# A third operand set, a second output place and another order of evictions, inversions and splits in a fused attention and feed-forward kernel

## The chip, the cores and the metric

One Trainium2 chip, one of its cores. The metric is the device time of one execution in microseconds; less is better. TensorE (PE) multiplies, VectorE (DVE), ScalarE (ACT) and GpSimd (POOL) do the rest, SyncE (SP) issues most transfers.

## The reference

Three blocks, for 4 batches, 8 heads, 576 positions, head size 64, width 512, all in float32:

```python
scores = scale * q @ k.T                       # per head
cum = cumsum(maximum(s, 0)); bias = -(cum[:, None] - cum[None, :])
attn = softmax(where(causal, -1e9, scores + minimum(bias, 0)))
x = attn @ v                                   # heads side by side: 576 x 512
h = maximum(x @ w_in, 0)                       # 512 -> 1024
c = cw[0]*h[t-1] + cw[1]*h[t] + cw[2]*h[t+1]   # along the sequence
x = (h * sigmoid(c)) @ w_out                   # 1024 -> 512
u = x + (x.T @ U @ V).T                        # mixes positions, rank 32
out = u + maximum(u @ w_ch1, 0) @ w_ch2        # 512 -> 2048 -> 512
```

## The kernel before

Everything is kept to about float32 precision with operands split into a high part (float32r) and a low part, so that each product of the feed-forward part is three matmuls (lines 1188 to 1192), and ACT writes the high part and DVE the low part of each operand. Widths of 576 are cut into two halves of 288.

**Heads.** Head n = 8a + h of batch a is worked in five steps g = 0 to 4 (`ATT_STEPS`). PE (line 1173): scores of chunks 0 and 1 at g 0, chunk 2 at g 1, chunk 3 at g 2; values (probabilities times v) one step behind; and the maximum scores of the *next* head, in three rounds, whose maxima DVE takes from PSUM (line 899); at g 3 PE turns the maxima into a row (line 1129). ACT (line 713) copies that row into `qc` (688), takes the exponentials (694), evicts the finished head from PSUM (703: its sums of exponentials, into `sums`; 706: its 64 output rows, into `x_raw`), and prepares keys and queries of head h + 2: `kb`, `qb` (673, 681). From n = 10 on ACT also writes the copies `kc`, `qc` (672, 680); for n below 10 DVE does (869, 871). DVE then subtracts for the low halves of `kb` and `qb` (878, 886). There are two sets of `kb`, `qb` and `qc`, so preparation of head n waits for the scores of n - 2 (670), and one output place in PSUM (`O0`), so values of a head wait for the eviction of the one before (1163).

**Pairs.** POOL gathers the sums of both heads of a pair over partitions (634), DVE inverts them (907), POOL stores them to memory (638) and loads them back spread over 64 partitions each (646), DVE multiplies (913), ACT and DVE split the pair into `x_hl` (711, 917). POOL's list is one queue in order: gather, gather, store (waits for the inversion), spread (waits for the store and for the multiplication of the pair before), next pair.

**Order.** Batch 0's heads run alone, beside them six weight blocks are loaded and split (793, 1019). Then bodies a = 1 to 3 (line 420) run batch a's 40 attention steps, and after each step the items that `PLAN[a]` (from `spread`, line 323, which deals items over steps by costs written by hand) puts there: `wi` and `wo` (the two products round the convolution), `gated`, `turn` (transposes), `rank`, `mix`, `split`, `up` and `down`. Body 1 leaves its first six steps without items; the first `wi` is at step (1, 1), `turn` runs from (4, 1) to (4, 4), `mix` from (5, 2) to (6, 2), the last `wi` of batch 0 at (3, 1). In bodies 2 and 3 step (0, 0) holds four `up` halves, the first `wi` follows at (0, 2), `turn` lies in (3, 0) to (4, 0), `mix` in (4, 2) to (5, 4). Step (7, 4) of bodies 1, 2, 3 holds four, three and three `down` halves. After the bodies `END` runs the rest without attention: eight `up` halves, then the first `wi` of batch 3. An item's PSUM bank is 6 or 7 by its half (in END also 4 or 5), and PE waits until the item before it in that bank is evicted (1199). Each engine follows the same lists in program order and waits on semaphores.

**The convolution** on DVE is three passes over 128 x 576: middle tap (956), left (958), right (961); ACT takes tanh (746), DVE gates (968), ACT and DVE split (752, 973). Weights of later blocks are made in body 1 and 2 in the same way (793, 1019).

Which step does what is in a few tables (lines 436 to 441), and the first product of an item waits for its operands tile by tile (1222).

## Time and profile before

| | us |
|---|---|
| median of 3 runs | 909.75 (909.56 to 910.51) |
| the profiled execution | 910.62 |
| its span, first to last instruction | 908.8 |
| PE busy (matmuls) | 861.6 |
| DVE busy | 468.5 |
| ACT busy | 372.5 |
| POOL busy | 50.6 |

The span is what the trace covers; the profiled execution's time is 1.8 us longer. Matmuls are pipelined and their ends are modelled, so PE that is shown busy may still be waiting in part. A timeline row begins with the start in us from the span's start and the duration; the brackets at its end say how long the engine had been idle and what released it.

### The profile page before, as it was taken

The page shows a single profiled execution, that of the slowest core. Times are in us where ns is not written, and L with a number is a line of the kernel's source. Part 1 is how long each engine was busy: PE and PEld are TensorE (multiplying, and loading weights), DVE is VectorE, ACT ScalarE, POOL GpSimd, SP SyncE. Part 2 cuts the span into 40 slices and gives each one's busy share as a digit, 9 for nine tenths or more (in the row PEclk, how much of TensorE's full clock was granted, in tenths as well). Part 3 has the DMA queues.
Part 4 walks back from the last instruction along what each step waited for, and adds up shares of the span by engine and source line. Part 5 has one row for each costly group of instructions (what it writes and reads, how often), then busy time and mean ns, then how long its engine had stood idle before and what let it go on. Part 6 is the DMA issues. An engine that isn't in the chain of part 4 may idle for free.

```text
span 908.8 us, 15655 instructions
## 1 busy us (share of the span) xinstructions
PE 861.6 (95%) x6184; PEld 809.2 (89%) x6184; DVE 468.5 (52%) x984; ACT 372.5 (41%) x709; POOL 50.6 (6%) x105
## 2 busy tenths in 40 slices
PE   4888898989999999999999999999999999999998
PEld 3666888879998999889998999988999999999998
DVE  6788694464445934555344871455323761442222
ACT  2777675554425634544332653444221431221110
POOL 3021000000000000000000000000000000000000
PEclk9999998989999999999999999999999999999999
DMA  7686945636663557336545454435444444274441
GB/s 162 164 228 157 305 141 189 222 73 199 214 209 104 188 167 259 127 106 212 180 152 177 129 172 145 134 100 184 146 145 169 141 174 150 94 240 182 150 175 53
DMA packets 64396, 150.36 MB, mean 165 GB/s; under 512 B 30026, under 2 KB 44362, under 8 KB 51780
## 3 DMA queue, kind: packets, MB, share of 16 engines
q1 hardware_dynamic: 61252, 144.50, 49.4%
q0 software_dynamic: 3072, 4.87, 2.1%
q8 instruction: 49, 0.80, 0.4%
q14 instruction: 23, 0.19, 0.1%
HBM read 119.15 MB, written 30.11 MB: 164 GB/s over the span
## 4 chain that ended last, share of the span: by engine, by line
PE 66%; DVE 13%; issue 10%; ACT 5%; DMA 4%; POOL 1%; SPq 1%; DVEq 0%; ACTq 0%; POOLq 0%
PE psum L1190 18%; PE psum L1192 18%; PE psum L1191 17%; PE psum L1169 5%; DVE work L958 2%; DVE psum L899 2%; PE psum L1116 2%; DVE work L961 2%; DMA few_scratch<-few 2%; PE psum L1148 2%; PE psum L1146 2%; DMA spread_out<-few_scratch 2%; DVE work L956 1%; ACT work L746 1%; DVE ybuf L973 1%
## 5 line engine op out<-in xcount | busy, mean ns | idle before, releaser
L1190 PE MATMUL psum<-r_hl,ring 128*128 128x288 f32 x512 | 153.6, 300 | 3.2 <-DVE r_hl L1001 1.7
L1190 PE MATMUL psum<-uu_hl,ring 128*128 128x288 f32 x512 | 153.2, 299 | 1.5 <-DVE r_hl L1001 1.5
L1192 PE MATMUL psum<-r_hl,ring 128*128 128x288 f32 x512 | 151.2, 295 | 0.0
L1191 PE MATMUL psum<-r_hl,ring 128*128 128x288 f32 x512 | 151.1, 295 | 0.0
L1192 PE MATMUL psum<-uu_hl,ring 128*128 128x288 f32 x512 | 151.0, 295 | 0.0
L1191 PE MATMUL psum<-uu_hl,ring 128*128 128x288 f32 x512 | 150.9, 295 | 0.0
L783 ACT ACTIVATE r_hl<-psum 128x288 fp32r<-128x288 f32 x128 | 52.5, 411 | 188.1 <-PE psum L1192 188.0
L1001 DVE SCALAR_TENSOR_TENSOR r_hl<-psum,r_hl 128x288 fp32r<-128x288 f32 x128 | 58.5, 458 | 134.7 <-ACT r_hl L783 134.6
L1169 PE MATMUL psum<-probs,va 128*65 128x320 f32 (+4 forms) x448 | 109.6, 364 | 6.5 <-ACT probs L694 6.3
L899 DVE CUSTOM_DVE_ANT_0 psum<-psum,key_late 128x512 f32<-128x512 f32 (+4 forms) x160 | 84.9, 564 | 57.1 <-PE psum L1116 56.8
L1190 PEld LDWEIGHTS psum<-r_hl,ring 128*128 128x128 f32 x512 | 96.6, 189 | 5.5 <-DVE u_acc L1013 2.7
L694 ACT ACTIVATE probs<-psum 128x320 f32<-128x320 f32 (+2 forms) x128 | 61.3, 501 | 92.6 <-PE psum L1153 59.8
L1190 PEld LDWEIGHTS psum<-uu_hl,ring 128*128 128x128 f32 x512 | 96.4, 188 | 2.2 <-DVE r_hl L1001 2.2
L1191 PEld LDWEIGHTS psum<-r_hl,ring 128*128 128x128 f32 x512 | 96.6, 189 | 0.3
L1191 PEld LDWEIGHTS psum<-uu_hl,ring 128*128 128x128 f32 x512 | 96.4, 188 | 0.1
L1192 PEld LDWEIGHTS psum<-r_hl,ring 128*128 128x128 f32 x512 | 96.4, 188 | 0.0
L1192 PEld LDWEIGHTS psum<-uu_hl,ring 128*128 128x128 f32 x512 | 96.2, 188 | 0.0
L1013 DVE TENSOR_TENSOR u_acc<-psum,u_acc 128x288 f32<-128x288 f32 x96 | 43.7, 456 | 98.5 <-PE psum L1192 98.4
L1190 PE MATMUL psum<-x_hl,ring 128*128 128x288 f32 x256 | 77.2, 302 | 5.6 <-DVE x_hl L917 4.8
L1146 PE MATMUL psum<-qb,kb 128*128 128x320 f32 (+4 forms) x224 | 79.2, 371 | 1.2 <-ACT qc L688 0.9
L1190 PE MATMUL psum<-ybuf,ring 128*128 128x288 f32 x256 | 77.5, 303 | 0.7 <-DVE u_acc L1013 0.7
L1191 PE MATMUL psum<-ybuf,ring 128*128 128x288 f32 x256 | 76.6, 299 | 0.0
(101 smaller groups left out, 1626.6 us busy)
## 6 DMA issues: line engine op xcount, KB each, us to landing
ring<-w_scratch SPq DMA_DIRECT2D x74, 1024.0 KB, 4.9
w_scratch<-ring SPq DMA_DIRECT2D x24, 1024.0 KB, 6.1
kq_raw<-in_kq_t SPq DMA_DIRECT2D x64, 288.0 KB, 5.0
stage<-in_w_ch SPq DMA_DIRECT2D x16, 512.0 KB, 4.7
spread_out<-few_scratch POOLq DMA_DIRECT2D x32, 144.0 KB, 3.2
out_t<-u_acc SPq DMA_DIRECT2D x16, 288.0 KB, 3.7
va<-in_v SPq DMA_DIRECT2D x32, 128.0 KB, 2.8
stage<-in_w_out SPq DMA_DIRECT2D x4, 512.0 KB, 6.5
```

The source lines that it names most:

```text
L694: act.activation(probs[:, c % 2, 0:WIDTH[c]], psum[:, c % 2, 0:WIDTH[c]], ACT.Exp).then_inc(exps.sem, 1)
L783: act.activation(r_hl[0][:, f, cols(half)], half_at("up", b, unit, f, half), ACT.Relu).then_inc(rh.sem, 1)
L899: dve.tensor_tensor_reduce(psf[:, at:at + width], psf[:, at:at + width], key_late[:, S - width:S], 1.0, LEAST, ALU.add, ALU.max, row_max[: ...
L958: dve.scalar_tensor_tensor(out=conv[i], in0=hid[:, i, 0:S], scalar=cw[:, 0, f:f + 1], in1=conv[i], op0=ALU.mult, op1=ALU.add).then_inc(cv. ...
L961: dve.scalar_tensor_tensor(out=conv[i], in0=hid[:, i, 2:S + 2], scalar=cw[:, 2, f:f + 1], in1=conv[i], op0=ALU.mult, op1=ALU.add).then_inc ...
L1001: dve.scalar_tensor_tensor(out=r_hl[1][:, f, cols(half)], in0=half_at("up", b, unit, f, half), scalar=0.0, in1=r_hl[0][:, f, cols(half)].b ...
L1013: dve.tensor_tensor(u_acc[:, d, cols(half)], half_at("down", b, unit, d, half), so_far[:, d, cols(half)], ALU.add)\
L1146: pe.matmul(o, kb[i][:, k0:k0 + P], qb[i][:, i0:i1], start=(x == 0), stop=False, skip_group_check=True)
L1169: mm = pe.matmul(psf[0:D + 1, O0 + i0:O0 + i1], va[i][:, t, 0:D + 1], probs[:, c % 2, at:at + w], start=first, stop=True, skip_group_check ...
L1190: pe.matmul(o, hi, m_hi, start=start, stop=False)
L1191: pe.matmul(o, hi, m_lo, start=False, stop=False)
L1192: return pe.matmul(o, lo, m_hi, start=False, stop=stop)
```

## The change

* Operands: a third set of `kb`, `qb` and `qc` for heads of batch 0, laid into `r_hl`, which is free until the first `up`. Preparation of head h + 2 moves from step 3 to step 1 (on DVE to step 2) for h below 6; heads 8 and 9 stay at step 3 with two sets.
* Output: even heads of batch 0 have a second place in PSUM, four banks on. Their eviction moves to step 0 of the next head, behind its first exponentials (head 7's stays at step 4).
* Even heads everywhere are evicted with their sums in one ACT instruction into `x_raw` (65 rows, with a column that adds the epsilon to row 64 alone). The sums of an even head thus lie in the row that the odd head's output takes: the odd eviction, and POOL's gather of the odd head, wait until the even head's gather has landed.
* In bodies, evictions of heads at whose last step a `turn`, `rank` or `mix` stands (heads 4 and 5 of body 1, heads 3, 4 and 5 of bodies 2 and 3) go behind that step's items.
* Inversions: the last pair's inversion of batches 1 to 3 moves to step (7, 4), ahead of the next body's step (0, 0) or of END; its normalisation in bodies 2 and 3 from (0, 1) to (0, 0), its split from (0, 2) to (0, 1). In batch 0 the others move from step 3 to 4.
* Batch 0's pairs 0 and 1 are split in step (0, 0) of body 1, not in heads 5 and 7. Pair 1's normalisation in bodies moves from (5, 3) to (6, 1), its split from (6, 0) to (7, 0).
* The weights' split beside batch 0 moves to step 3 on both engines (from 1 on ACT and 2 on DVE).
* For batch 0 the middle tap is an ACT copy with a scale per partition.
* The first `wi`, `wo` and `up` of a batch run all tiles but the last of both halves, then the last tile of each.

```diff
+        def nth_pair(n):
+            return n % 3 if n < H else n % 2
+        def pair_before(n):
+            return max(n - 3, -2) if n < H else n - 2
...
         qc = [sb(f"qc{i}", [KROWS, S], F32R) for i in range(2)]
+        kb, qb, qc = kb + [r_hl[0][:, 0, :]], qb + [r_hl[0][:, 1, :]], qc + [r_hl[0][0:KROWS, 2, :]]
...
+        def out_at(n):
+            return O0 + 4 * BANK * (n < H and n % 2 == 0)
...
         END = order(B - 1, second(B - 2, UNITS // 2, UNITS)) + flat(second(B - 1, 0, UNITS))
-        END_INVERT, END_NORMALISE, END_SPLIT = 2, 5, {0: NPAIR - 2, 6: NPAIR - 1}
+        END_NORMALISE, END_SPLIT = 5, {0: NPAIR - 2, 6: NPAIR - 1}
...
-        X_SPLIT = [{(5, 0): 0, (7, 0): 1}, {(4, 0): 0, (6, 0): 1}]
-        X_SPLIT_LAST = [{}, {(0, 2): (NPAIR - 2,), (1, 0): (NPAIR - 1,)}, {(0, 0): (NPAIR - 2,), (0, 2): (NPAIR - 1,)}]
-        NORMALISE = [(4, 6), (3, 5, 7)]
-        INVERT_LAST = [(0, 1), (0, 0)]
-        NORMALISE_LAST = [(0, 4), (0, 1)]
+        EVICT_LATE = {(a, h) for a in PLAN for h in range(H - 1)
+                      if any(x[0] in ("turn", "rank", "mix") for x in PLAN[a][GROUPS * h + GROUPS - 1])}
+        X_SPLIT = {(4, 0): 0, (7, 0): 1}
+        X_SPLIT_LAST = [{}, {(0, 0): (0, 1), (0, 3): (NPAIR - 2,), (1, 0): (NPAIR - 1,)}, {(0, 0): (NPAIR - 2,), (0, 1): (NPAIR - 1,)}]
+        NORMALISE = [{(4, 2): 0, (6, 2): 1}, {(3, 3): 0, (6, 1): 1, (7, 3): 2}]
+        NORMALISE_LAST = [(0, 4), (0, 0)]
...
+                pool.wait_ge(s_zero, 1)
+                pool.memset(eps_col[:, :], 0.0).then_inc(s_eps, 1)
+                pool.wait_ge(s_eps, 1)
+                pool.memset(eps_col[D:D + 1, :], EPS).then_inc(s_eps, 1)
...
-                    pool.wait_ge(evict.sem, evict.value(a * H + h, 1))
-                    row = sums[D * (1 - x):D * (1 - x) + 1, h // 2 % 2, :]
+                    n, m = a * H + h, a * NPAIR + h // 2
+                    if x:
+                        pool.wait_ge(few_in.sem, few_in.value(m, 16))
+                    pool.wait_ge(evict.sem, evict.value(n, 1) if x else evict.value(n))
+                    row = sums[0:1, h // 2 % 2, :] if x else x_raw[D:D + 1, h // 2, :]
                     pool.dma_start(few[0][x * D:(x + 1) * D, :], row).then_inc(few_in.sem, 16)
...
-                    mm_s.wait(act, n - 2)
+                    mm_s.wait(act, pair_before(n))
...
                 def evict_head(a, h):
                     n, m = a * H + h, a * NPAIR + h // 2
-                    o, sm = D * (h % 2), D * (1 - h % 2)
+                    out = out_at(n)
                     mm_pv.wait(act, n)
+                    if h % 2 == 0:
+                        xl_done.wait(act, m - NPAIR)
+                        act.activation(x_raw[0:D + 1, h // 2, :], psf[0:D + 1, out:out + S], ACT.Identity, bias=eps_col[0:D + 1, :])\
+                           .then_inc(evict.sem, 2)
+                        return
                     if m >= 2:
                         few_in.wait(act, m - 2)
-                    act.activation(sums[sm:sm + 1, h // 2 % 2, :], psf[D:D + 1, O0:O0 + S], ACT.Identity, bias=EPS)\
+                    act.activation(sums[0:1, h // 2 % 2, :], psf[D:D + 1, out:out + S], ACT.Identity, bias=EPS)\
                        .then_inc(evict.sem, 1)
-                    xl_done.wait(act, m - NPAIR)
-                    act.activation(x_raw[o:o + D, h // 2, :], psf[0:D, O0:O0 + S], ACT.Copy).then_inc(evict.sem, 1)
+                    few_in.wait(act, m, 16)
+                    act.activation(x_raw[D:2 * D, h // 2, :], psf[0:D, out:out + S], ACT.Copy).then_inc(evict.sem, 1)
...
                 def attention_step(a, h, g):
                     if g == TURN[a > 0]:
                         max_to_row(a, h + 1)
-                    if g == 3 and not a:
-                        prepare_keys(a, h + 2)
-                        prepare_queries(a, h + 2)
-                    if g == 4:
+                    if g == 4 and (a or h == H - 1) and (a, h) not in EVICT_LATE:
                         evict_head(a, h)
                     for c in {0: (0, 1), 1: (2,), 2: (3,)}.get(g, ()):
                         exponentials(a, h, c)
-                    if (h, g) in X_SPLIT[a > 0]:
-                        x_high(a, X_SPLIT[a > 0][h, g])
+                    if g == 0 and h and not a:
+                        evict_head(a, h - 1)
+                    if g == (1 if h < H - 2 else 3) and not a:
+                        prepare_keys(a, h + 2)
+                        prepare_queries(a, h + 2)
+                    if a and (h, g) in X_SPLIT:
+                        x_high(a, X_SPLIT[h, g])
                     for pair in X_SPLIT_LAST[min(a, 2)].get((h, g), ()):
                         x_high(a - 1, pair)
...
+                    if g == 4 and (a, h) in EVICT_LATE:
+                        evict_head(a, h)
...
+                def middle_tap(b, f):
+                    m = b * FT + f
+                    relu.wait(act, b, 2 * f + 2)
+                    yl_done.wait(act, m - 2)
+                    act.activation(conv[f % 2], hid[:, f % 2, 1:S + 1], ACT.Copy, scale=cw[:, 1, f:f + 1]).then_inc(cv.sem, 1)
...
                     if kind == "wi":
                         hidden(b, i, half)
+                        if half and not b:
+                            middle_tap(b, i)
                         if i and not half:
                             gate(b, i - 1)
...
                     attention_step(0, h, g)
-                    if g == 1 and h in WEIGHTS_HEADS:
+                    if g == 3 and h in WEIGHTS_HEADS:
                         weights_high(MADE[WEIGHTS_HEADS.index(h)])
                 act.wait_ge(s_hid, 1)
+                act.wait_ge(cw_in, 48)
...
-                    if g == 3 and not a:
+                    if g == (2 if h < H - 2 else 3) and not a:
                         highs(a, h + 2)
                         key_low(a, h + 2)
                         query_low(a, h + 2)
-                    if g == 3 and h in (2, 4, 6):
+                    if a and (h, g) in X_SPLIT:
+                        x_low(a, X_SPLIT[h, g])
+                    if g == 4 - (a > 0) and h in (2, 4, 6):
                         invert_few(a, h // 2 - 1)
-                    if g == 2 + (a > 0) and h in NORMALISE[a > 0]:
-                        normalise_few(a, NORMALISE[a > 0].index(h))
+                    if (h, g) in NORMALISE[a > 0]:
+                        normalise_few(a, NORMALISE[a > 0][h, g])
                     if g == 2 and a:
                         key_low(a, h + 2)
                     if g == 3 and a:
                         query_low(a, h + 2)
+                    if (a, h, g) == (1, 0, 2):
+                        normalise_few(0, NPAIR - 2)
                     if (a, h, g) == (1, 0, 1):
-                        normalise_few(0, NPAIR - 2)
-                    if a and (h, g) == INVERT_LAST[a > 1]:
-                        invert_few(a - 1, NPAIR - 1)
+                        invert_few(0, NPAIR - 1)
+                    if a and (h, g) == (H - 1, 4):
+                        invert_few(a, NPAIR - 1)
                     if a and (h, g) == NORMALISE_LAST[a > 1]:
                         normalise_few(a - 1, NPAIR - 1)
...
-                    dve.tensor_scalar(conv[i], hid[:, i, 1:S + 1], cw[:, 1, f:f + 1], None, ALU.mult).then_inc(cv.sem, 1)
+                    if b:
+                        dve.tensor_scalar(conv[i], hid[:, i, 1:S + 1], cw[:, 1, f:f + 1], None, ALU.mult).then_inc(cv.sem, 1)
...
-                    if g == 2 and h in WEIGHTS_HEADS:
+                    if g == 3 and h in WEIGHTS_HEADS:
                         weights_low(MADE[WEIGHTS_HEADS.index(h)])
...
                 for x, item in enumerate(END):
-                    if x == END_INVERT:
-                        invert_few(B - 1, NPAIR - 1)
...
-                        evict.wait(pe, n - 1)
+                        evict.wait(pe, max(n - 2, -1) if n < H else n - 1)
+                    out = out_at(n)
...
+                def first_products(item, tiles, m_hi, m_lo, ready):
+                    if item[-1] == 0:
+                        other = (*item[:-1], 1)
+                        products(item, tiles, m_hi, m_lo, ready, range(tiles - 1))
+                        if BEFORE[other]:
+                            evicted(BEFORE[other])
+                        products(other, tiles, m_hi, m_lo, None, range(tiles - 1))
+                    return products(item, tiles, m_hi, m_lo, ready, range(tiles - 1, tiles))
...
                 def wi(item):
                     _, b, _, f, half = item
                     x_ready = lambda k: xl_done.wait(pe, b * NPAIR + k)
-                    products(item, KT, *x_hl, x_ready if f == 0 and half == 0 else None).then_inc(mm_wi.sem, 1)
+                    (products(item, KT, *x_hl) if f else first_products(item, KT, *x_hl, x_ready)).then_inc(mm_wi.sem, 1)
```

Left out of the diff: that `kb`, `qb`, `qc` are indexed by `nth_pair(n)` wherever they were by n modulo 2, and `out_at(n)` in place of `O0` in the values and the evictions; that `wo` and `up` call `first_products` as `wi` does; a memset of the third `qc`'s constant rows.

## Rows read from the trace of the kernel before

**Rows 1.** The page: busy time of each engine, share of the span.

```profile
PE 861.6 (95%) x6184; PEld 809.2 (89%) x6184; DVE 468.5 (52%) x984; ACT 372.5 (41%) x709; POOL 50.6 (6%) x105
```

**Rows 2.** Busy us (x instructions) by stretch: PE, PEld, DVE, ACT, POOL; PEclk, DMA, GB/s.

```profile
50.00:70.00 20.00, 16.92 (x100) 12.54 (x100) 17.26 (x43) 15.20 (x27) 3.72 (x7) 1.00 0.82 230
104.00:124.00 20.00, 19.51 (x142) 17.88 (x141) 17.78 (x33) 14.59 (x28) 0.52 (x1) 1.00 0.59 187
134.00:140.80 6.80, 3.92 (x28) 3.03 (x27) 6.73 (x17) 4.87 (x8) 0.00 (x0) 0.90 0.76 273
140.80:147.60 6.80, 6.80 (x35) 6.64 (x34) 3.18 (x5) 2.22 (x5) 0.00 (x0) 0.59 0.39 157
150.00:176.00 26.00, 25.98 (x192) 24.82 (x191) 7.94 (x13) 10.64 (x20) 0.00 (x0) 1.00 0.67 224
192.00:198.80 6.80, 5.26 (x28) 3.78 (x26) 5.88 (x13) 6.18 (x12) 0.52 (x1) 0.91 0.45 109
198.80:205.60 6.80, 6.80 (x34) 5.77 (x33) 4.80 (x14) 3.01 (x5) 0.00 (x0) 0.59 0.01 3
```

**Rows 3.** Timeline, heads 2, 3 and 8: start us, us, engine, line, operation [idle before, releaser].

```profile
32.87 0.39 PE L1146 MATMUL psum<-qb,kb 128*128 128x320 f32 x1
...
32.92 0.67 ACT L681 ACTIVATE qb<-kq_raw 128x576 fp32r<-128x576 f32 x1
...
33.61 0.64 ACT L703 ACTIVATE sums<-psum 1x576 f32<-1x576 f32 x1
...
34.77 0.75 DVE L886 SCALAR_TENSOR_TENSOR qb<-kq_raw,qb 64x576 fp32r<-64x576 f32 x1
...
34.95 0.77 ACT L694 ACTIVATE probs<-psum 128x320 f32<-128x320 f32 x2
...
35.55 0.70 DVE L899 CUSTOM_DVE_ANT_0 psum<-psum,key_late 128x512 f32<-128x512 f32 x1
...
38.00 0.80 DVE L899 CUSTOM_DVE_ANT_0 psum<-psum,key_late 128x576 f32<-128x576 f32 x1
...
38.72 1.22 DVE L1019 TENSOR_TENSOR ring<-stage,ring 128x1024 fp32r<-128x1024 f32 x1
...
40.81 0.39 PE L1146 MATMUL psum<-qb,kb 128*128 128x320 f32 x1
...
40.98 0.45 DVE L869 CAST kc<-kb 64x576 fp32r<-64x576 f32 x1 [1.04 <-ACT kb L673]
...
80.87 0.39 PE L1146 MATMUL psum<-qb,kb 128*128 128x320 f32 x1
```

**Rows 4.** Groups by line: busy us, mean ns | idle before, what ended it.

```profile
L752 ACT ACTIVATE ybuf<-work 128x576 fp32r<-128x576 f32 x32 | 21.9, 685 | 8.5 <-DVE work L968 8.0
...
L956 DVE TENSOR_SCALAR work<-hid,cw 128x576 f32<-128x576 f32 x32 | 16.5, 516 | 11.0 <-ACT hid L737 10.9
```

**Rows 5.** Waits of PE: a group by line, then timeline rows of PE.

```profile
L1190 PE MATMUL psum<-x_hl,ring 128*128 128x288 f32 x256 | 77.2, 302 | 5.6 <-DVE x_hl L917 4.8 <-ACT hid L737 0.8
...
96.03 0.40 PE L1190 MATMUL psum<-x_hl,ring 128*128 128x288 f32 x1 [0.80 <-DVE x_hl L917]
...
140.29 0.27 PE L1129 MATMUL psum<-ident_r,row_max 128*1 128x128 f32 x1 [2.88 <-DVE row_max L899]
```

**Rows 6.** Timeline of all engines, bodies 1 and 2, turn and mix stages.

```profile
180.04 0.64 ACT L703 ACTIVATE sums<-psum 1x576 f32<-1x576 f32 x1
...
182.56 0.36 PE L1190 MATMUL psum<-ybuf,u_hl 128*128 128x256 f32 x1 [1.50 <-DVE ybuf L980]
...
195.41 0.40 PE L1261 MATMUL psum<-v,ybuf 96*128 96x288 f32 x1 [1.20 <-DVE work L991]
...
375.99 0.40 PE L1190 MATMUL psum<-uu_hl,ring 128*128 128x288 f32 x1 [1.25 <-DVE r_hl L1001]
```

**Rows 7.** Line 638, store of the inverted sums: issue durations and landing.

```profile
L638 POOL DMA_DIRECT2D few_scratch<-few x16: 562/562/578, 44.0 to 697.4; - x16
...
DMA to landing us min/median/max: 1.7/3.0/5.1
```

**Rows 8.** Line 634, gather of a head's sums: issue durations and landing.

```profile
L634 POOL DMA_DIRECT2D few<-sums x32: 516/518/718, 26.6 to 689.0; - x32
...
DMA to landing us min/median/max: 1.7/3.1/6.9
```

49 lines of the change are left out of this document (27 added, 22 removed).

## The prediction

> **What bounds the kernel now.** I read the page's busy shares first [rows 1]: PE is busy 861.6 of 908.8 us, so at most 47.2 us of the span are gaps, and the next engine, DVE, stands at 468.5. Then I cut the span into stretches [rows 2]. While batch 0's heads run alone (50 to 70 us) PE has 16.92 of 20 us, but DVE has 17.26 and ACT 15.20: PE waits for a ring of three engines. In the convolution of batch 0 (104 to 124) PE has 19.51, DVE 17.78, ACT 14.59. In 134 to 140.8 PE falls to 3.92 of 6.8 with DVE at 6.73: DVE is the bound there. Right after it the granted clock is 0.59 on average for 6.8 us, most of it at the 1.2 GHz level, and the same in 198.8 to 205.6, after a stretch with PE at 5.26 of 6.8. Elsewhere, as in 150 to 176 (25.98 of 26), PE is full but for single waits [rows 5, 6]. So a change can win in the first 206 us and at single late waits.
>
> The profiled execution took 910.62 us round a span of 908.8; the median of the runs is 909.75, 0.87 less. I sum changes of the profiled execution and take them off the median. About 0.2% (1.8 us) is what a measurement of this kernel can tell from no change.
>
> **Heads alone.** [Rows 3] show one period, from scores at 32.87 to scores at 40.81: 7.94 us; the five to 80.87 take 8.01 each. ACT runs query preparation (32.92), two evictions of the head before (33.61 and one like it) and only then the exponentials at 34.95. DVE starts the first maximum of the next head at 35.55, behind casts and lows (the last at 34.77) that wait for ACT's preparation. With a third set of operands the preparation of head h+2 needs not wait for head h's scores, and moves behind exponential 2 of head h. Evictions go behind the exponentials, as values of the next head have another output place. PE then runs the maximum scores of head h+1 straight behind scores of head h, and the first maximum, now 2.68 us behind the first scores, could start about 1.3 sooner (by the two evictions, 2 x 0.64, that no longer stand in ACT's list there). That ring would be 7.94 - 1.3 = 6.6 us.
>
> DVE's own list is longer. Maxima with a wait inside take 35.55 to 38.80 = 3.25; the weights' low half 1.22; two casts and two lows 2 x 0.45 + 2 x 0.75 = 2.4 [rows 3]. Sum 6.85 us for a head with weights. Heads 2, 4 and 6 add a reciprocal of nine columns (below a cast's 0.45 of 576, taken at 0.2), heads 4 and 6 a normalise (0.75, as a low half of the same width), head 3 has U and V in place of weights, between one and two weights' halves (1.2 and 2.4), taken at 2.0. So heads 1 to 5 need about 6.85, 7.05, 7.6, 7.8, 6.85 = 36.2 against 5 x 8.0 = 40.0: 3.8 won, and 1.2 once for the earlier first maximum, 5.0. Heads 6 and 7 prepare heads 8 and 9, which again have two sets and stay in the old place, but the weights' split moves from ahead of them to behind them. DVE now fills its 1.04 wait for ACT (before the cast at 40.98 [rows 3]) with the 1.22 of weights; then it can't: about 1.0 to 1.2 is lost in each, 2.0 in sum. Low halves of pairs 0 and 1 (0.75 each) leave heads 5 and 7 and return in the first steps of body 1, together with two ACT copies of 0.685 [rows 4]: nothing won. POOL gets three memsets ahead of the first exponentials; bounds 0 and +1, taken at 0, since POOL is busy for 50.6 us in all and the first loads are awaited there [rows 1]. A joint eviction of an even head takes one instruction of 0.64 for two; ACT has slack, so nothing. Last, the first product of body 1 waits 0.80 for the last pair's low half [rows 5], and with the other half's nine products run ahead of it (9 x 0.135 = 1.2, by 25.98/192 in 150 to 176 [rows 2]) this wait is covered. Term: -5.0 + 2.0 - 0.8 = -3.8. Bounds: 0 (heads 6 to 8 give all back) and -8 (PE's own work, 16.92/20 x 7.94 = 6.7 us a head, is all that is left in seven heads).
>
> The new order adds a wait. An odd head's second eviction now waits until POOL's transfer of the even head's sums has landed, since both share a row of x_raw. That transfer stands on POOL behind the pair before: reciprocal, store (median 3.0 to landing, 1.7 to 5.1), two spread issues (1.1, each like the store's 0.56), own issue 0.5 and landing (median 3.1, 1.7 to 6.9) [rows 7, 8]. From the reciprocal this is 0.5 + 3.0 + 1.1 + 3.1 = 7.7 us; ACT comes there about one head, 7.0 to 7.3, later. At the medians ACT is held some 0.5 us, with exponential 2 and 3 queued behind it and PE's values behind those, and that fits in the slack that DVE leaves. Three pairs do this; I count 0.5 in all, -3.3 for the part.
> The Trainium skill, page DMA: Bandwidth & Descriptors, section Anatomy of one DMA, gives such a transfer a fixed 2.0 us. By it this wait would be nothing and the part -3.8; the trace's landing is longer at the median, and it decides.
>
> **Middle tap to ScalarE, batch 0.** Eight DVE instructions of 0.516 leave (4.1 us), eight ACT ones of about 0.685 (as the other 576 column copies and tanh) come, 5.5 us [rows 4]. ACT has 5.4 of 20 us free, DVE 2.2 [rows 2], so DVE is relieved and ACT goes from 0.73 to 0.86. A tap now starts right behind the relu on its own engine, but the chain relu to last tap grows by about 0.2. Bounds: -4.1 and +2 (ACT queues the relus behind it, whose evictions PE waits for). Only part of the stretch hangs on DVE, and ACT is nearly as full: I take half, -2.0.
>
> **The clock.** A stretch of 6.8 us at 0.59 costs 6.8 x 0.41 = 2.8 [rows 2]. The fall at 140.8 came after PE had waited 2.88 for the last maximum [rows 5] with DVE full. DVE is freed of some 3 us of taps ahead of that point, so the wait shrinks to about 1 and the fall should go: -2.8, bounds 0 and -5.6 (the second too). The second follows the mix stage, and I leave it in.
>
> **Turn and mix of body 1.** At 180.04 ACT evicts head 4 (1.28 us) ahead of the last turned tile, and PE waits 1.50 for it at 182.56 [rows 6]. At (5, 4) eviction (1.28) and a normalise ahead of the mixes stand before a wait of 1.20 at 195.41. Late evictions, and the normalise moved to (6, 1), take about 1.3 and 0.9: -2.2, bounds 0 and -2.7. In body 2 an eviction of this kind stands ahead of the relu that leads to the 1.25 of waiting at 375.99 [rows 6]; with a smaller one in body 3 -1.5, bounds 0 and -2.5.
>
> **Last pair sooner.** PE waits 4.8 in all for x_hl at first products, 0.80 of it in batch 0, so 4.0 in the three others [rows 5]. The chain is reciprocal, store, spread, normalise, ACT's copy, low half. The reciprocal moves ahead of step (0, 0), which holds four product halves of 12 x 0.135 = 1.6 us, and its input has landed by the end of step (7, 4), where three or four such halves lie behind the eviction. All three waits go: -4.0. Against it, the first two halves now end 0.4 us apart instead of 1.6, so the next half finds its bank still being emptied: by the like of the 0.8 that PE waits for hid in the same row, I take 0.3 at three first wi and 0.5 at the first up of batch 0: +1.3. Term -2.7, bounds -4.0 and 0.
>
> **Sum.** -3.3 - 2.0 - 2.8 - 2.2 - 1.5 - 2.7 = -14.5. PE is full behind each of these places, so they add up. Profiled: 910.6 - 14.5 = 896.1; median: 909.75 - 14.5 = 895.2.
>
> **Rivals.** (a) Both falls of the clock go and heads run nearer to PE's bound: -2.8 and -3.5 more, 888.9. For it: PE's share before the second fall is 5.26 of 6.8, and the late evictions fill 2 us of that; against: the first fall needed a much emptier stretch (3.92). Chance 0.22. (b) ScalarE becomes the bound of the convolution (+2 instead of -2), the hole at 140 stays and with it the fall: +4.0 + 2.8, 902.0. For it: ACT at 0.86, with preparation, eviction and relu in one queue; against: DVE at 0.99 before the hole. Chance 0.22. The rule that speaks for this rival is in the Trainium skill, page ScalarE: Activation LUTs, section Rules for kernel authors: it sends a mul to VectorE, not to ScalarE. By it the tap's term is its upper bound and the sum 899.2. The rows agree on the duration (0.516 against 0.685), but none says which engine ends later. (c) The change doesn't quicken the heads: DVE's list, lengthened in heads 6 to 8, gives back what heads 1 to 5 win, and the first part is 0: 898.5, inside the forecast's own range; half of its chance below is this. (d) Slower: the chain on POOL. With landings at their longest (5.1 and 6.9) ACT is held 0.5 + 5.1 + 1.1 + 6.9 - 7.2 = 6.4 us at heads 3, 5 and 7, and PE's clock falls in two of these holes: 3 x 6.4 for the 0.5 counted, and 5.6: 24.3 over the forecast, 919.5. It decides from about 5 us a pair on (3 x 5 takes the 14.5). Against: 32 such landings have their median at 3.1. Chance 0.04. Within 0.2%, with gains eaten by waits I don't see: 0.03.
>
> The forecast, 890 to 899 for its own part, has 0.49. Range: from 884.5 (rival a with its best bounds) to 904.5 (rival b with one more small wait). Faster 0.93, same 0.03, slower 0.04.
>
> **What would show it.** The distance of scores to scores in heads 2 to 5 at 6.9 to 7.8 us, in heads 6 and 7 near 9.0; DVE near 0.95 in 40 to 60; scores of head 8 about 3 us sooner than 80.87. A tap on ACT of 0.68. No wait over 2 us before the last maximum of the convolution, and one fall of the clock, not two. First wi of batches 1 to 3 without a wait for x_hl, and small waits for hid or r_hl behind it. ACT idle ahead of an odd eviction below 1 us. The forecast is wrong if heads 2 to 5 stay above 7.7, if the hole at 140 stays, or if PE's busy time grows.

## The result and the profile after

| | before | after |
|---|---|---|
| median of 6 runs each, us | 909.65 (908.01 to 910.81) | 926.51 (922.81 to 934.26) |
| profiled execution, us | 910.62 | 928.91 |
| its span, us | 908.8 | 927.1 |
| mean granted clock of PE | 0.992 | 0.976 |

The change makes the kernel slower: ratio 1.0194, 95% interval 1.0151 to 1.0237. The forecast was 895.2 us, the range 884.5 to 904.5; the measured time lies above it.

The page's busy line answers to [rows 1]. Columns: engine, busy us, share, instructions.

```profile
PE 869.4 (94%) x6184; PEld 816.0 (88%) x6184; DVE 463.1 (50%) x976; ACT 368.5 (40%) x701; POOL 51.9 (6%) x108
```

PE's instructions are the same 6184, its busy time is 7.8 us more, and its gaps grew from 47.2 to 57.7 us: 7.8 + 10.5 = 18.3, the whole difference of the spans. With the same instructions it can grow only where they take longer, so the clock comes next. By stretch, in the columns of [rows 2], the first line in the place of its first row, then five stretches of a low clock:

```profile
50.00:70.00 20.00, 14.74 (x79) 11.05 (x79) 12.12 (x30) 11.44 (x19) 2.63 (x5) 0.83 0.66 180
```

```profile
284.80:291.60 6.80, 3.66 (x15) 3.35 (x15) 3.00 (x8) 1.65 (x4) 0.00 (x0) 0.65 0.00 0
506.60:513.40 6.80, 2.19 (x9) 2.19 (x10) 3.00 (x8) 1.28 (x3) 0.00 (x0) 0.65 0.03 6
100.40:107.30 6.90, 2.11 (x9) 1.82 (x8) 2.97 (x8) 1.64 (x4) 0.00 (x0) 0.65 0.94 347
76.60:83.40 6.80, 5.16 (x21) 3.84 (x21) 3.29 (x12) 1.89 (x4) 1.18 (x3) 0.65 0.71 168
52.70:59.50 6.80, 3.74 (x12) 2.54 (x13) 3.01 (x6) 4.51 (x7) 0.52 (x1) 0.65 0.46 103
```

These windows begin some 2 us ahead of the lower clock, hence 0.65. Moved onto it, two of the seven read:

```profile
102.49:109.32 6.83, 3.93 (x14) 3.35 (x14) 3.67 (x9) 2.77 (x5) 0.00 (x0) 0.50 0.81 321
204.89:211.72 6.83, 6.83 (x26) 5.25 (x25) 4.89 (x15) 1.95 (x5) 0.00 (x0) 0.50 0.24 57
```

Before there were two such stretches, from 139.5 and 197.5 on. Now there are six and a shorter one at 150; four of the five shown first lie at a wait of PE of 4.8 to 5.5 us, the one of the window from 76.60 at a wait of 1.38 for `row_max`. These are the four long waits (PE's timeline; in brackets the idle time before the instruction and what ended it):

```profile
55.76 3.47 PE L1223 MATMUL psum<-probs,va 128*65 128x192 f32 x10 [4.98 <-ACT probs L724]
...
105.39 0.61 PE L1244 MATMUL psum<-x_hl,ring 128*128 128x288 f32 x1 [4.79 <-DVE x_hl L971]
...
287.94 0.61 PE L1244 MATMUL psum<-uu_hl,ring 128*128 128x288 f32 x1 [4.96 <-DVE r_hl L1056]
...
511.21 0.61 PE L1244 MATMUL psum<-uu_hl,ring 128*128 128x288 f32 x1 [5.52 <-DVE r_hl L1056]
```

The single matmul behind each of the last three takes 0.61 us against 0.30 elsewhere: the granted clock there is 0.50, which is the lower level, 1.2 GHz.

Each of the four has one transfer behind it. First the engine that PE names, then POOL's list, which is one queue:

```profile
43.05 0.64 ACT L718 ACTIVATE qc<-psum 1x576 fp32r<-1x576 f32 x1
...
54.45 0.64 ACT L742 ACTIVATE x_raw<-psum 64x576 f32<-64x576 f32 x1 [8.13 <-DMA few<-x_raw]
...
103.08 0.76 DVE L967 TENSOR_TENSOR x_raw<-x_raw,spread_out 128x576 f32<-128x576 f32 x1 [6.73 <-DMA spread_out<-few_scratch]
...
271.43 0.21 DVE L961 RECIPROCAL few<-few 128x9 f32<-128x9 f32 x1
285.25 0.76 DVE L967 TENSOR_TENSOR x_raw<-x_raw,spread_out 128x576 f32<-128x576 f32 x1 [5.96 <-DMA spread_out<-few_scratch]
494.15 0.20 DVE L961 RECIPROCAL few<-few 128x9 f32<-128x9 f32 x1
508.52 0.76 DVE L967 TENSOR_TENSOR x_raw<-x_raw,spread_out 128x576 f32<-128x576 f32 x1 [6.52 <-DMA spread_out<-few_scratch]
```

```profile
39.48 0.57 POOL L666 DMA_DIRECT2D few_scratch<-few  x1 [6.00 <-DVE few L961]
44.12 1.31 POOL L674 DMA_DIRECT2D spread_out<-few_scratch  x2 [4.08 <-DMA few_scratch<-few]
47.02 0.10 POOL L684 MEMSET hid<- 128x4 f32 x1 [1.59 <-DVE v L1127]
47.26 0.52 POOL L662 DMA_DIRECT2D few<-x_raw  x1
54.70 0.52 POOL L662 DMA_DIRECT2D few<-sums  x1 [6.93 <-DMA few<-x_raw]
...
271.93 0.56 POOL L666 DMA_DIRECT2D few_scratch<-few  x1 [5.54 <-DVE few L961]
279.32 1.04 POOL L674 DMA_DIRECT2D spread_out<-few_scratch  x2 [6.82 <-DMA few_scratch<-few]
```

In the first step of batch 0's head 4 ScalarE's eviction of head 3 stands 8.13 us until POOL's gather of head 2 has landed; that gather was issued only at 47.26 behind a spread and a clear of `hid` that waits for VectorE, and took 7.2 us to land. In bodies 2 and 3 VectorE's first normalisation comes 13.8 and 14.4 us behind the reciprocal. VectorE stands 5.96 and 6.52 us at it, with the low halves `r_hl` (L1056) that PE's `up` products need queued behind.

Where the 18.3 us arose is read from ScalarE's row of maxima, once a head (L718 after, L688 before). Three of after's rows:

```profile
92.85 0.64 ACT L718 ACTIVATE qc<-psum 1x576 fp32r<-1x576 f32 x1 [0.61 <-PE psum L1182]
113.82 0.64 ACT L718 ACTIVATE qc<-psum 1x576 fp32r<-1x576 f32 x1
...
300.64 0.64 ACT L718 ACTIVATE qc<-psum 1x576 fp32r<-1x576 f32 x1
```

| row of head | 4 | 5 | 9 | 10 | 16 | 17 | 24 | 25 | end |
|---|---|---|---|---|---|---|---|---|---|
| before | 47.56 | 55.78 | 88.74 | 103.82 | 247.27 | 285.14 | 468.50 | 502.56 | 908.8 |
| after | 43.05 | 57.31 | 92.85 | 113.82 | 256.30 | 300.64 | 483.35 | 523.26 | 927.1 |
| difference | -4.5 | +1.5 | +4.1 | +10.0 | +9.0 | +15.5 | +14.9 | +20.7 | +18.3 |

So the heads do run quicker, 4.5 us ahead at head 4. Of these 1.1 are there at the row of head 1 already (22.63 for 23.73), where one program differs from execution to execution: experiments 5, 10 and 11 below leave batch 0's heads as they were and have that row at 22.50, 22.61 and 23.64. They lose 6.0 in one head, 2.6 until head 9, 5.9 at the start of body 1, 6.5 and 5.8 at the starts of bodies 2 and 3. How the loss before head 10 is divided is this execution's own: experiments 1 and 6 don't change these heads and have row 9 at 97.76 and 98.79, row 10 at 112.52 and 113.27.

### The profile page after: what moved, and what is told of

The parts are those of the page before. It is cut to its first block, busy times and chain, and to the rows that moved or that the text cites. A ratio compares the mean times of both kernels' runs of the same rounds, so it can differ in the third digit from the quotient of the medians.

```text
span 927.1 us, 15680 instructions
## 1 busy us (share of the span) xinstructions
PE 869.4 (94%) x6184; PEld 816.0 (88%) x6184; DVE 463.1 (50%) x976; ACT 368.5 (40%) x701; POOL 51.9 (6%) x108
## 4 chain that ended last, share of the span: by engine, by line
PE 71%; DVE 12%; issue 6%; ACT 5%; DMA 5%; POOL 0%; DVEq 0%; ACTq 0%; POOLq 0%
PE psum L1244 19%; PE psum L1246 18%; PE psum L1245 18%; PE psum L1223 7%; PE psum L1169 2%; PE psum L1201 2%; PE psum L1199 2%; DVE psum L953 2%; DMA spread_out<-few_scratch 2%; DVE work L1013 2%; DVE work L1016 2%; DMA few_scratch<-few 1%; ACT work L793 1%; DVE work L1011 1%; PE psum L1206 1%
## 5 line engine op out<-in xcount | busy, mean ns | idle before, releaser
L1244 PE MATMUL psum<-uu_hl,ring 128*128 128x288 f32 x512 | 155.2, 303 | 12.3 <-DVE r_hl L1056 12.3
L1246 PE MATMUL psum<-uu_hl,ring 128*128 128x288 f32 x512 | 152.6, 298 | 0.0
L1245 PE MATMUL psum<-uu_hl,ring 128*128 128x288 f32 x512 | 152.5, 298 | 0.0
L1056 DVE SCALAR_TENSOR_TENSOR r_hl<-psum,r_hl 128x288 fp32r<-128x288 f32 x128 | 58.1, 457 | 136.2 <-ACT r_hl L830 135.9
L1223 PE MATMUL psum<-probs,va 128*65 128x320 f32 (+4 forms) x448 | 114.4, 377 | 9.2 <-ACT probs L724 9.1
L1244 PEld LDWEIGHTS psum<-uu_hl,ring 128*128 128x128 f32 x512 | 97.8, 191 | 13.5 <-DVE r_hl L1056 13.5
L1245 PEld LDWEIGHTS psum<-uu_hl,ring 128*128 128x128 f32 x512 | 98.1, 192 | 0.2
L1246 PEld LDWEIGHTS psum<-uu_hl,ring 128*128 128x128 f32 x512 | 97.8, 191 | 0.0
L1223 PEld LDWEIGHTS psum<-probs,va 128*65 128x65 f32 x448 | 60.5, 145 | 21.5 <-ACT probs L724 11.7
L1244 PE MATMUL psum<-ybuf,ring 128*128 128x288 f32 x256 | 76.9, 300 | 0.7 <-DVE u_acc L1068 0.7
L1199 PE MATMUL psum<-qb,kb 128*128 128x320 f32 (+4 forms) x210 | 76.3, 380 | 1.1 <-ACT qc L718 0.9
```

Source lines behind the costliest of these rows:

```text
L1056: dve.scalar_tensor_tensor(out=r_hl[1][:, f, cols(half)], in0=half_at("up", b, unit, f, half), scalar=0.0, in1=r_hl[0][:, f, cols(half)].b ...
L1199: pe.matmul(o, kb[i][:, k0:k0 + P], qb[i][:, i0:i1], start=(x == 0), stop=False, skip_group_check=True)
L1223: mm = pe.matmul(psf[0:D + 1, out + i0:out + i1], va[i][:, t, 0:D + 1], probs[:, c % 2, at:at + w], start=first, stop=True, skip_group_che ...
L1244: pe.matmul(o, hi, m_hi, start=start, stop=False)
L1245: pe.matmul(o, hi, m_lo, start=False, stop=False)
L1246: return pe.matmul(o, lo, m_hi, start=False, stop=stop)
```

## The experiments

Three theories. **T**: two new waits on POOL's transfers, ScalarE's for the gather and VectorE's for the spread, with the clock falls behind them, are the loss. **C**: the clock falls come from uneven feeding of PE by the new order, whatever the transfers do. **L**: longer lists on ScalarE and VectorE, from the moved splits, cost. Every experiment was timed beside the kernel before on the same chip. "Row 9" is ScalarE's row of maxima of head 9.

### 1. Normalisation of the last pair at its place of before

```diff
-        NORMALISE_LAST = [(0, 4), (0, 0)]
+        NORMALISE_LAST = [(0, 4), (0, 1)]
```
(the last pair's split in bodies 2 and 3 moves from (0, 1) to (0, 2) with it)

> The changed kernel with the last pair's normalise back at step (0, 1) and its split at (0, 2); the inversion stays at (7, 4). Theory T (transfer chain): the new normalise at (0, 0) holds DVE until POOL's spread has landed, and PE waits 4.96 and 5.52 us behind it and loses a clock fall each (2.8). Then this run wins 14 to 16 us on the changed kernel's 926.5: 911 to 913, no PE wait above 2 us between 270 and 300 or 495 and 520. Rival C (clock): the falls come from PE being fed unevenly in the whole changed order, so the waits go but the falls stay: about 916. Rival L (longer lists: ScalarE and the moved splits are what costs): no more than 3 us won, 924.

Measured: 915.36 us, ratio 1.0068 (1.0043 to 1.0094), 11.2 us less than the change (by both intervals within about 4.5 us either way). That is less than theory T's 14 to 16 and near C's 916, but C's reason does not hold: both 5 us waits in bodies 2 and 3 and their clock falls are gone, the five stretches that are left lie before 211 us. With the reciprocal at 270.46 and the normalisation at 284.71 the chain is still 14.25 us long, but now covered, as VectorE works at other things in it:

```profile
284.71 0.76 DVE L967 TENSOR_TENSOR x_raw<-x_raw,spread_out 128x576 f32<-128x576 f32 x1 [0.18 <-DMA spread_out<-few_scratch]
```

ScalarE's waits for the gather stay: 8.19, 3.02 and 2.62 us.

### 2. Two evictions for every head

```diff
-                    if h % 2 == 0:
-                        act.activation(x_raw[0:D + 1, h // 2, :], psf[0:D + 1, ...], ACT.Identity, bias=eps_col[...])
-                        return
-                    few_in.wait(act, m, 16)
+                    o, sm = D * (h % 2), D * (1 - h % 2)
```

> The changed kernel with even heads evicted in two instructions again (sums into their own tile, 64 rows into x_raw) and without the odd eviction's and the gather's wait for the even head's transfer. Theory T: ScalarE's waits of 8.13 and 1.76 us at heads 4 and 6 go, with the holes on PE behind them (4.98) and up to three clock falls before 110 us; the first wi of body 1, at 105.4, comes at 93 or sooner. 12 to 18 us won: 909 to 914. Rival C: the wait goes and is worth 5 to 7, the falls stay: 919 to 921. Rival L: two evictions cost ScalarE what the wait did: 925.

Measured: 921.78 us, ratio 1.0138 (1.0110 to 1.0166). Only 4.7 us are won where 12 to 18 had been expected, and that difference has itself an uncertainty of about 4.7; the two kept executions differ by more, 9.3 us of span. ScalarE's wait and PE's 4.98 are gone. Three stretches at the lower clock before 110 us stay (3.4, 6.8 and 3.4 us long; the change has three of 6.8 there), and the first `wi` is at 95.1, not at 93 or sooner. VectorE's 6.38 and 6.79 us at the normalisations of bodies 2 and 3, which this edit doesn't touch, stay with their clock falls.

### 3. Both

> Both edits at once. Theory T: 926.5 less 14 to 16 and less 12 to 18, 893 to 900, below the kernel before (909.7), with two clock falls or fewer. Rival C: 908 to 912, five falls or more. Rival L: 922.

Measured: 906.25 us, ratio 0.9972 (0.9951 to 0.9993), that is 20.3 us less than the change and 9.1 less than experiment 1, so beside the late normalisation the two evictions have a clear share. The sum of the two single repairs is 4.4 less than 20.3, which is within the noise of the four medians (about 5). The two waits are the whole loss and somewhat more. The kept trace has two clock falls, as theory T said, where C had five or more; but the time is outside T's 893 to 900 as well: row 9 comes at 92.28, still 3.5 us later than before. PE waits 3.02 us at 58.16, in a stretch with full DMA engines; "issue" means that the profile names no releaser. Its clock is low for 6.8 us from 57.6 and from 78.1 (the second and third window below begin 1.4 to 1.9 us later):

```profile
58.16 0.77 PE L1214 MATMUL psum<-probs,va 128*65 128x320 f32 x1 [3.02 <-issue]
```

```profile
50.00:60.00 10.00, 6.93 (x40) 5.21 (x39) 6.85 (x18) 5.84 (x10) 0.56 (x1) 0.88 1.07 283
59.50:66.30 6.80, 6.80 (x34) 5.52 (x34) 3.30 (x8) 3.98 (x6) 1.55 (x3) 0.64 0.55 117
79.50:86.30 6.80, 6.60 (x29) 4.61 (x27) 3.24 (x7) 4.52 (x7) 1.78 (x4) 0.60 0.44 112
```

### 4. Both, middle tap on VectorE

```diff
-                    if b:
+                    if True:
                         dve.tensor_scalar(conv[i], hid[:, i, 1:S + 1], cw[:, 1, f:f + 1], None, ALU.mult)
```
(and ScalarE's `middle_tap` isn't called)

> Both edits, and the middle tap of batch 0 back on VectorE. If the tap on ScalarE wins as I had it (-2 of bounds -4 and +2), this is 2 us above the run with both edits; if ScalarE is the bound of the convolution it is up to 2 below. Theory T says nothing on it beyond 893 to 904; Rival L has this run 5 us or more below the one with both edits.

Measured: 906.19 us, ratio 0.9966 (0.9945 to 0.9987). No difference from experiment 3, though with intervals of 2 us either way one such pair could hide the 2 us that were forecast (experiment 10 is the second pair). The wait at the last maximum of the convolution is 2.87 us, and 2.26 with the tap on ScalarE.

### 5. The kernel before with the body's edits alone

```diff
+        EVICT_LATE = {(a, h) for a in PLAN for h in range(H - 1)
+                      if any(x[0] in ("turn", "rank", "mix") for x in PLAN[a][GROUPS * h + GROUPS - 1])}
-        X_SPLIT = [{(5, 0): 0, (7, 0): 1}, {(4, 0): 0, (6, 0): 1}]
+        X_SPLIT = [{(5, 0): 0, (7, 0): 1}, {(4, 0): 0, (7, 0): 1}]
-        NORMALISE = [(4, 6), (3, 5, 7)]
+        NORMALISE = [{(4, 2): 0, (6, 2): 1}, {(3, 3): 0, (6, 1): 1, (7, 3): 2}]
+                    if a and (h, g) == (H - 1, 4):
+                        invert_few(a, NPAIR - 1)
```
(with `first_products`; heads alone and the tap as before)

> Edit: the kernel before, with heads alone and the tap as they were (two operand sets, two evictions at the head's own end, pair 3's normalisation of a batch at (0,1)), and only the body's edits put in: the split of pair 3 inverted at the end of its own head 7 in bodies 1 to 3 and ahead of the end, evictions behind the turn, rank and mix items' other work, batch 0's pairs 1 and 2 of body normalisation at their new steps, and first products of wi, wo and up run for three tiles of both halves before the fourth. Theory T (two waits on POOL's transfers, and the clock falls that they bring, are what costs; heads alone gain nothing net since they run into full DMA engines): heads alone as before, so first wi at 96 us with before's wait, then the bodies give what the earlier runs gave behind head 9 (about 5 us in the profile of the run with both repairs, 248.7 us to the end, and 1 to 4 more from the first body): 900 to 904 us, and below the run with both repairs (906). Theory C (the clock falls come from the uneven feeding of the bodies by the new order): falls appear in the bodies also here, over 908 us. Theory L (moved steps and longer lists of ScalarE cost): 907 to 912 us.

Measured: 903.32 us, ratio 0.9929 (0.9911 to 0.9948), as theory T had it. The body's edits are worth some 6 us by themselves. In its profile row 10 is at 103.93 (before 103.82), row 17 at 282.51 (285.14), row 25 at 498.23 (502.56). Of the waits in [rows 6] that at 182.56 is gone (stretch from row 12 to 13, 36.54 before, 35.17 now: 1.4 us won); 1.20 us for `work` at 193.31 and 1.25 us for `r_hl` at 373.35 stay. The starts of bodies 2 and 3, from row 16 to 17 and 24 to 25, take 36.50 and 32.38 us for 37.87 and 34.06, and from row 25 to the end it is 404.5 for 406.2. The wait at 140 is 2.88 us as before, with the clock fall behind it.

### 6. The change with block reloads of batches 1 to 3 cut to an eighth

```diff
-                    sp.dma_start(ring[:, place, :].bitcast(F32), w_scratch[q])
+                    n = ring.shape[2] // (8 if b else 1)
+                    sp.dma_start(ring[:, place, 0:n].bitcast(F32), w_scratch[q][:, 0:n])
```

> Edit: the changed kernel, with every reload of a ring block in bodies 1 to 3 cut to its first eighth, so most of the weights of those bodies are stale: it leaves that part out. Theory T in its stronger form (VectorE's wait at (0,0) is long because pair 3's store and spread share the queues with 1 MB block loads): the chain from reciprocal to normalisation falls from 13.8 and 14.4 us to 8 to 9 us, VectorE's wait at (0,0) from 6.0 and 6.5 to under 1.5 us, TensorE's two waits of 5 us for r_hl to under 2, and the time falls by 10 to 16 us (their two clock falls gone too), to 911 to 917. The rival (the chain is its own length at any load, and the step is simply two steps too early): the chain stays above 12 us, the waits stay over 4 us each, and the time is 922 or more.

Measured: 912.49 us, ratio 1.0028 (1.0008 to 1.0048), 14.0 us less than the change, with nothing changed in any engine's list but the size of 72 of the 74 reloads (seven eighths of each are left out):

```profile
271.16 0.21 DVE L962 RECIPROCAL few<-few 128x9 f32<-128x9 f32 x1
...
279.58 0.76 DVE L968 TENSOR_TENSOR x_raw<-x_raw,spread_out 128x576 f32<-128x576 f32 x1 [0.58 <-DMA spread_out<-few_scratch]
...
486.02 0.20 DVE L962 RECIPROCAL few<-few 128x9 f32<-128x9 f32 x1
...
493.78 0.75 DVE L968 TENSOR_TENSOR x_raw<-x_raw,spread_out 128x576 f32<-128x576 f32 x1
```

The same chain takes 8.4 and 7.8 us here and 13.8 and 14.4 beside the full reloads. PE's two waits and the clock falls at 285 and 507 are gone. So the chain's length is the other transfers', as theory T says, and not its own. The stretches of the first such chain in the kernel before and in the change, in the columns of [rows 2], show a DMA share of 0.50 against 0.69:

```profile
270.20:278.70 8.50, 8.50 (x65) 8.24 (x64) 2.43 (x9) 2.38 (x5) 1.60 (x3) 1.00 0.50 160
271.40:285.20 13.80, 11.58 (x85) 11.02 (x83) 3.59 (x9) 3.58 (x8) 1.60 (x3) 1.00 0.69 219
```

### 7. Both, second early store moved to head 6

```diff
-                        if nth < len(EARLY):
+                        if nth == 0:
                             store_block(MADE[nth])
+                    if (h, g) == (6, 0):
+                        store_block(MADE[1])
```

> Edit: the run with both repairs, with SyncE's store of the second early block (1 MB, issued at 45.9 us there) moved to the start of head 6. If the hole at head 5 (TensorE waits 3.0 us at 58.2 for values whose load was queued in a stretch of DMA share 1.08, and a clock fall of 6.8 us at half level behind it) is the transfers' (theory T), that wait falls under 1 us, the fall at 59 us goes, head 5 comes 3 to 6 us sooner, and the time is 901 to 904 us. If the hole is the order of ScalarE's longer list (theory L), it stays and the time is 906 within 2 us. A new wait can come in its place at head 7, where the ring place is written again only when the store has landed: then 906 to 909.

Measured: 907.67 us, ratio 0.9984 (0.9965 to 1.0002): no gain over experiment 3. The wait of 3.02 us at 58 is now 1.34 at 59.06 (the clock is low behind it all the same), but another of 2.17 us came at 75.57, in the stretch with the moved store (DMA share 0.98 in 70 to 80), and the clock is low there again. Row 9 is at 92.08. This is the expectation's third case: it looks as if the store made one hole and makes another where it is put, though PE's new waits are booked to `row_max` and `probs` and not to a transfer.

### 8. Experiment 1 with lighter transfers in heads alone

```diff
+                    if (h, g) == (6, 0):
+                        store_block(MADE[1])
-                        load_raw(nth + 2)
+                        load_raw(nth + 2, 4)
```
(the first and the second edit of experiment 7; the 4 loads a quarter of the block)

> Edit: the late-normalisation run (joint evictions kept), with the second early store moved to the start of head 6, and the loads of raw weights at heads 3 to 7 of heads alone cut to a quarter, so the weights made from them are wrong: it leaves that part out. Theory T for the joint evictions (ScalarE's eviction of head 5 waits for POOL's gather of head 4, which was landed late, 7 us, under the 1 MB store): the gather lands in 2 to 3 us, ScalarE's wait of 8 us at 54 falls to under 4 us, and what is left is POOL's own order (spread of the pair before, then the clear of hid); the time falls from 915 to 905 to 910. The rival (the gather's issue, not its landing, is late): the wait stays at 6 us or more, and the time within 3 us of 915.

Measured: 910.26 us (904.44 to 915.42), ratio 1.0007 (0.9979 to 1.0035). The time fell by 5, but the expected step did not show: ScalarE still stands 7.23 us for the gather, as POOL issues it at 50.32 and it lands at 56.6. The kept trace is of an execution of 915.35, among the slowest of the eight, so it does not show where the 5 us were won. (The eviction that waits is head 3's and the gather head 2's; the expectation names them one pair too late.) DMA engines are full although the block store and three quarters of each raw load are gone:

```profile
44.00:50.00 6.00, 5.87 (x40) 4.48 (x38) 5.71 (x12) 3.26 (x7) 1.05 (x2) 1.00 0.98 182
50.00:54.00 4.00, 2.65 (x17) 1.88 (x17) 2.80 (x11) 0.00 (x0) 0.62 (x2) 1.00 1.11 203
```

About 200 GB/s at a full share, against 399 in a stretch with 1 MB block stores (experiment 12, 92 to 96 us). By number most packets are small, of 1132 in 48 to 58 us 753 are under 512 B; but by time it is the loads of keys and queries (288 KB each, in packets of 4608 B) that fill 0.80 of the 1.11 in 50 to 54 us, and packets under 512 B only 0.29. The wait comes from both the late issue and a landing of 6 us under the heads' own loads. The 1 MB store is not needed for it; taking the loads of keys and queries away was not tried.

### 9. Both, weights' split at its place of before

```diff
-                    if g == 3 and h in WEIGHTS_HEADS:
+                    if g == 1 and h in WEIGHTS_HEADS:
                         weights_high(MADE[WEIGHTS_HEADS.index(h)])
-                    if g == 3 and h in WEIGHTS_HEADS:
+                    if g == 2 and h in WEIGHTS_HEADS:
                         weights_low(MADE[WEIGHTS_HEADS.index(h)])
```

> Edit: the run with both repairs, with the weights' split of heads alone back at its place of before (ScalarE after the third exponential's step, VectorE one step sooner than in the change). In the run with both repairs heads 6 and 7 took 10.6 and 10.2 us against 8.0 and 9.1 before; in head 6 VectorE's low part (1.23 us) and the reciprocal stood ahead of the maxima, TensorE waited 1.37 us at 77.4 for row_max, and its clock was at half level for 6.8 us from 79.5. If that place of the split is the cause (theory L), heads 6 and 7 take 8 to 9.3 us each, the fall at 79.5 goes, and the time is 901 to 904 us. If the cause is only that these heads catch up with the transfers (theory T), the waits move to another place and the time stays 905 to 908.

Measured: 902.94 us, ratio 0.9923 (0.9897 to 0.9950), 3.3 less than experiment 3. From row 7 to rows 8 and 9 (heads 6 and 7 of the expectation) 8.1 and 9.1 us, where experiment 3 had 10.6 and 10.2; row 9 is at 83.71, 5.0 sooner than before. VectorE's timeline of experiment 3, with the weights ahead of the next head's maxima:

```profile
75.36 1.23 DVE L1065 TENSOR_TENSOR ring<-stage,ring 128x1024 fp32r<-128x1024 f32 x1
76.50 0.21 DVE L952 RECIPROCAL few<-few 128x9 f32<-128x9 f32 x1
76.62 0.67 DVE L944 CUSTOM_DVE_ANT_0 psum<-psum,key_late 128x512 f32<-128x512 f32 x1
```

PE waited 1.37 us for these maxima at 77.41 and then ran 6.8 us at the low clock. With the weights back, one step sooner, PE's wait there is 0.48 and the fall is gone. This one is theory L's.

### 10. Experiment 5 with the middle tap on ScalarE

```diff
                         hidden(b, i, half)
+                        if half and not b:
+                            middle_tap(b, i)
```
(VectorE's middle tap then for b > 0 alone, as in the change)

> Edit: the bodies-only run, with the first body's middle tap on ScalarE as in the change. The bodies-only run keeps TensorE's wait of 2.88 us for row_max at 140.4 and the clock fall behind it; with both repairs and the tap on ScalarE the wait was 2.26 us, with the tap back on VectorE 2.87. If the tap is what shortens the wait here, it is 2.3 us or less, and if the shorter wait spares the clock fall, the time is 899 to 901.5 us; if it spares nothing, 902 to 904, no difference that can be measured. If ScalarE is the bound in the convolution, 905 or more.

Measured: 903.88 us, ratio 0.9941 (0.9919 to 0.9964): no difference from experiment 5. The wait at 140 is 2.28 for 2.88 us, as expected, but PE has two new ones for ScalarE's exponentials, and the clock still falls at 140:

```profile
110.75 0.75 PE L1183 MATMUL psum<-probs,va 128*65 128x320 f32 x2 [1.37 <-ACT probs L695]
...
129.96 0.75 PE L1183 MATMUL psum<-probs,va 128*65 128x320 f32 x2 [1.56 <-ACT probs L695]
```

### 11. Experiment 5 without first products

```diff
-                    (products(item, KT, *x_hl) if f else first_products(item, KT, *x_hl, x_ready)).then_inc(mm_wi.sem, 1)
+                    products(item, KT, *x_hl, x_ready if f == 0 and half == 0 else None).then_inc(mm_wi.sem, 1)
```
(the same for `wo` and `up`)

> Edit: the bodies-only run without the first products (three tiles of both halves ahead of the fourth), each half's four tiles in order as before. By my forecast's terms the turn, mix and first-product parts are worth 2 us together and the later evictions and sooner inversions 4; the first products' share shows in the waits for x_hl at 96 us (0.8 us), for hid at 289 (1.25 us in bodies 2 and 3) and for r_hl at 367 to 376 (1.2 us). Expected with them taken out: 903 to 906 us, thus at most 2.5 us slower than bodies-only. The rival: they carry most of the gain, and without them the time is 907 or more.

Measured: 902.36 us, ratio 0.9921 (0.9896 to 0.9946). The first products are worth nothing that can be measured. Without them PE waits 0.89 us for `x_hl` at 96.55, and later only what it waits with them (0.80 for `hid`, 1.25 and 0.86 twice for `r_hl`). What is left for the gain of experiment 5 is the later evictions, the sooner inversions and pair 1's moved steps, which no run takes apart. The wait for the last maximum is 2.88 us at 140.81 here too, yet this trace has no clock fall behind it; its only one is at 194. From row 16 to 17 and 24 to 25 this run takes 36.42 and 32.12 us.

### 12. Experiment 9, tap on VectorE, without first products

> Edit: the weights-back run (third operand set and two output places for heads alone, two evictions of every head, pair 3's normalisation at (0,1), weights' split at its place of before) with the tap back on VectorE and without first products. Head 9's row of maxima came at 83.7 us in the weights-back run against 88.7 before, 5.0 sooner; from head 10 (100.6, 104.3) to head 16 it took 143.5 us there and 140.0 in the run without first products, which keeps the tap on VectorE, had no wait of 1.3 and 1.6 us for probs at heads 11 and 12 and no clock fall at 140. If the two gains add, 897 to 900 us, faster than every kernel so far. If the first body gives the sooner heads back (body-bound by the transfers of 1 MB blocks, which do not come sooner, or by a clock fall at 138), 900 to 903, no difference from weights-back.

Measured: 902.03 us (901.54 to 905.75), ratio 0.9924 (0.9901 to 0.9946). Row 9 is at 82.91, 5.8 us sooner than before; row 10 is at 102.83, 1.0 sooner:

```profile
87.32 1.33 PE L1212 MATMUL psum<-probs,va 128*65 128x320 f32 x2 [1.72 <-ACT probs L721]
```

```profile
88.00:92.00 4.00, 4.00 (x17) 3.76 (x16) 1.11 (x2) 0.32 (x1) 0.00 (x0) 0.50 1.02 276
92.00:96.00 4.00, 3.27 (x14) 2.93 (x13) 1.86 (x7) 1.27 (x3) 0.00 (x0) 0.50 1.00 399
```

The clock is at its lower level for those 8 us and 10.2 us in all, from 87.0 on. Half of PE's 9.25 busy us in it would be 4.6 us, an estimate of what the fall costs, of the 4.8 given back. Experiments 5, 9, 11 and 12 are 0.7 to 0.8% faster than the kernel before, and their intervals overlap: quicker heads (9, 12) add nothing that can be measured to what the bodies' edits give by themselves (5, 11).

## Why the prediction was wrong

**Last pair sooner (-2.7 forecast): the step that failed most.** I moved the reciprocal ahead and wrote that its input has landed; the waits for `x_hl` in bodies 2 and 3 are indeed gone. But the change also moves VectorE's normalisation one step ahead, to (0, 0), and I never priced VectorE's own wait there, nor what is queued behind it. The trace of before showed that chain as 8.6 and 9.1 us, with VectorE waits of 2.3 and 2.8 us already at the later step. Moved, the chain lies beside 1 MB reloads and takes 13.8 and 14.4 us: experiment 6 shows that these reloads make the difference, and experiment 1 that the place of the normalisation is worth 11.2 us. By the rows of the table above, the starts of bodies 2 and 3 cost 6.5 and 5.8 us and the end wins 2.4: +9.9 for the -2.7. With the normalisation left at (0, 1) the term would even have been too small: experiment 5 wins 1.4, 1.7 and 1.8 us at the same three places, 4.9.

**The chain on POOL (+0.5 forecast).** The mechanism was in the text as rival (d), with a price of up to 6.4 us a pair and a chance of 0.04; measured are 8.13 and 1.76 us of ScalarE's idle time. ScalarE came there 7.3 us behind the reciprocal (38.98 to 46.3), as forecast; the chain took 15.4 us for 7.7. Two things were left out of its sum: the clear of `hid`, which stands in POOL's list ahead of the gather and waits 1.59 us for VectorE, and that landings are not drawn afresh each time. I took medians of 3.0 and 3.1; just in this stretch they were 4.4 for the store and 7.2 for the gather. The gather's was there to be read: the same pair's gather, issued at 49.70 in the kernel before, landed after 6.9 us at the same DMA share of 1.05, and nothing waited for it then. The rival also missed the other half of the loss, so its 919.5 was below the 926.5.

The Trainium skill, page DMA: Bandwidth & Descriptors, section Anatomy of one DMA, has a fixed 2.0 us for such a transfer. The landings after the change, by its line for the store, don't agree where it matters (its least landing, 1.7, is near the page's figure, its median and largest are not):

```profile
L666 POOL DMA_DIRECT2D few_scratch<-few x16: 562/562/578, 39.5 to 713.3; - x16
...
DMA to landing us min/median/max: 1.7/3.7/7.1
```

**Heads alone (-3.8 without that wait).** The ring of three engines was read right as far as head 4: rows 2, 3, 4 come 7.0 us apart (29.08, 36.01, 43.05). Rows 4 to 6 don't keep that pace even without the wait (9.9 and 9.0 us in experiment 9, 8.2 and 8.0 before). The price of the moved weights' split was named (1.0 to 1.2 in heads 6 and 7) but too small: behind PE's wait of 1.37 the clock fell, and experiment 9 takes 3.6 us off these two heads. With the split back, row 9 is 5.0 and 5.8 sooner than before (experiments 9 and 12), but 2.0 of either is there at row 1 already, which scatters; from row 1 to row 9 the gain is 3.0 and 3.9, near the term. What failed last is that this is kept: the start of body 1 gives it back.

**The clock (-2.8).** The wrong sign. I took one fall away and added none. The wait before the last maximum shrank to 2.26, not to about 1, and its fall stayed, half as long; and all four new waits of 4.8 to 5.5 us came with a fall, as did one of 1.38, while the new one of 1.33 at 122 came with none: seven low stretches for two. The share of it is PE's busy time, +7.8 of the 18.3 us.

**Middle tap (-2.0).** It takes 0.778 us on ScalarE, not 0.685, and moves nothing measurable (experiments 4 and 10): the last wait of the convolution shrinks by 0.6, and two waits of 1.4 and 1.6 us for exponentials appear. The Trainium skill, page ScalarE: Activation LUTs, section Rules for kernel authors, would send this multiply to VectorE; the durations agree with it (0.515 on VectorE), and the time says neither way.

**Turn, mix and later evictions (-2.2 and -1.5).** About a third of it came. The late eviction takes the wait of 1.50 before the last turned tile, 1.4 us by experiment 5. The mix stage's wait of 1.20 and the 1.25 in body 2 stay to the hundredth: moving the eviction in ScalarE's list behind these items changed neither, so it was not what ended last. **First products (-0.8 within the first term, +1.3 against):** nothing, experiment 11. The sum of the body's edits, 4.9 + 1.4 = 6.3 us, is that of experiment 5.

**Adding up.** "PE is full behind each of these places, so they add up" holds for the bodies and not for the first 100 us, where what the heads win is given back before row 10.

That quicker heads are given back at the start of body 1 is shown by rows 9 and 10 of experiments 9 and 12. Whether the transfers there (share 1.0 from 88 us on) or the clock fall alone does it was not separated: experiment 9 has no fall at 88 to 96, and gives back 1.8 of its 5.0 us (row 10 at 100.62), experiment 12 with the fall 4.8 of 5.8.

A third cause stands in the change itself and was not tried. It moves the normalisation of batch 0's pair 2 in body 1 from step (0, 1) to (0, 2), behind the last pair's inversion, and POOL's spread of the last pair waits for it. In the kernel before the spread waited only for its store (89.05); in experiment 9 the store has landed at 83.52 and the spread is held by VectorE (the first line is of the kernel before, the others of experiment 9):

```profile
89.05 0.53 POOL L646 DMA_DIRECT2D spread_out<-few_scratch  x1 [1.50 <-DMA few_scratch<-few]
```

```profile
83.79 0.74 DVE L958 TENSOR_TENSOR x_raw<-x_raw,spread_out 128x576 f32<-128x576 f32 x1
...
85.09 0.53 POOL L671 DMA_DIRECT2D spread_out<-few_scratch  x1 [2.70 <-DVE x_raw L958]
```

The chain from that pair's reciprocal to its normalisation takes 7.2 to 7.5 us where the step is the old one (before, experiments 5, 10, 11) and 10.3 to 10.4 in experiments 2, 3, 4, 7, 9 and 12; PE waits 0.80 us for `x_hl` before and 1.82 in experiment 9. Putting this one step back is the first thing to try.

## What to carry to other kernels

A wait that is moved ahead on an engine's in-order list has to be priced as a wait of everything behind it, with the length that its chain has beside the transfers of the new place, not of the old one. Look at the DMA share of both stretches before a duration to landing is carried over, and at the worst landing of rows in the same stretch rather than the median of all. A hole of 1.4 to 5 us in TensorE's work may cost more in the clock: PE was busy 3.9 to 6.8 us in the six long stretches at half the clock, so by an estimate each cost 2 to 3.4 us beside the hole.

## What the runs showed of the hardware

- The same store, spread and normalisation chain took 7.8 to 8.4 us with light neighbours and 13.8 to 14.4 beside 1 MB reloads (experiment 6 against the change). The 2.2 KB of one gather took 7.2 us to land in the change and 6.9 in the kernel before, both at a DMA share of 1.05, and 1.7 us at the least.
- A DMA share of about 1.0 can be 399 GB/s (1 MB block stores, packets of 8 KB) or 182 to 203 GB/s (loads of keys and queries in packets of 4608 B by most of the time, packets under 512 B by number). Cutting the large transfers did not free the engines for the small one (experiment 8).
- Six of the change's seven stretches at the lower clock lasted 6.83 us, with PE busy for as little as 3.93 us of it or as much as all of it. A wait of the same length did not always bring one: 1.7 us for probs at 87 to 88 us brought a fall in experiment 12 and none in experiment 9, and 2.88 us at 140 brought one before and in experiment 5 and none in experiment 11. The version with the fewest in its trace, experiment 11, also scatters least (900.98 to 903.02 in 6 executions; experiment 3, with two, 901.88 to 910.17 in 10).
- ScalarE's multiply by a column of scales took 0.778 us for 128x576 where its copy takes 0.64 to 0.69; its eviction of 65 rows with a bias column took 0.727, of 64 rows 0.643.
